# Last block of an attention, expert and convolution kernel: one conv tap on ScalarE, the gate product on VectorE, output tiles spread over a batch's jobs

## The chip, the cores and the metric

One core of a Trainium2 chip runs the program. The metric is the device time in microseconds (us), the median of three runs of the same program. One further execution was recorded by the hardware profiler; all durations below come from it.

## The reference, cut to what matters

Three stages run one after the other: attention, a mixture of experts, and a gated feed-forward block with a convolution along the sequence. The change touches only the last one:

```python
def _moe2_ref(x, w_in, conv_w, w_out):          # x 4 x 576 x 512, w_in 512 x 1024, conv_w 3 x 1024, w_out 1024 x 512
    h = np.maximum(x @ w_in, 0.0)
    hp = zero-pad h by one row at both ends of the sequence
    for k in range(3):
        conv_out += conv_w[k][None, None, :] * hp[:, k:k + S, :]
    gate = 1.0 / (1.0 + np.exp(-conv_out))
    return h * gate @ w_out
```

## The kernel before, in words

The last block works on B = 4 batches of S = 576 tokens. D = 512 is KD = 4 blocks of 128, F = 1024 is KF = 8 blocks. Its unit of work is a **job**: one batch and one block f of 128 hidden channels, 32 jobs in all, job j being batch j // 8 and block j % 8. Each matrix product is done in three matmuls of fp32r operands (high x high, high x low, low x high), so each operand exists as a high part, written by a copy, and a low part, the difference.

What a job runs, engine by engine:

- TensorE (`tensor_block`): 24 matmuls of 288 columns (L1301: two halves of 288 tokens, 4 blocks of D, 3 products) into one of two `wide_bank`s. Ahead of them, where the job has one due, it transposes a token tile (L1283, `turn`).
- ScalarE (`scalar_block`): the high part of a due token tile (L1380), the ReLU out of `wide_bank` into `h_pad` (L1402), the sigmoid of the job before (L1385), and the high part of the gated result of two jobs before (L1393, `g_highs`).
- VectorE (`vector_block`): the low part of a due token tile (L1334, `x2_lows`), the scaling by the expert weight of the tile due two jobs later (L1328, `scale`), the three taps of the convolution (L1358 for the first, L1360 twice), then the low part of the gated result of two jobs before (L1341, `g_lows`).
- GpSimd (`pool_block`): gathers of token tiles by indirect DMA (L1261), and the product of `h_pad` and the gate (L1275), in place in `conv`.

Tokens come in 20 tiles, five for a batch (the fifth has 64 rows). The five of batch 0 are all due at job 0; tile 5(b + 1) + f - 2 is due at the blocks f = 2 to 6 of batch b (`due`). TensorE and ScalarE handle a tile at its job, VectorE scales it two jobs earlier.

**Output tiles.** The result is also computed by tiles of 128 tokens, 18 in all, each 24 matmuls of 512 columns (L1313) into one of two `row_bank`s; ScalarE copies each to `out_sb` (L1417) and issues its store. `outputs(b)` gives the tiles that follow the last job of batch b: none behind batch 0, five behind batch 1, four behind batch 2 and nine behind batch 3. The gated results lie in `g_tr`, a ring of two batches, so the first `g_highs` of batch b waits until the tiles of batch b - 2 have been computed. At the end of every batch VectorE and ScalarE also drain the pipeline: sigmoid, product, high and low parts of the last two jobs.

**Order.** Each engine runs its own list in the order written, with semaphores in between. TensorE may run ahead: `above(pe, hp_ready, j - 1)` lets job j start once the ReLU of job j - 2 is done. `h_pad` and `conv` have three buffers; the ReLU waits for the product of three jobs before, the taps for the low part of three jobs before. At the start of the block ScalarE waits for `pad_ready`, behind three clears of whole `h_pad` buffers on GpSimd (L1268); VectorE scales all five tiles and only then computes the first low part; TensorE starts job 0 when all five low parts are there.

Of the kernel before, what the change touches and what calls it, by code (L numbers as in the profile page):

```python
# [7 lines left out]
P = 128  # L8
F32 = mybir.dt.float32
# [717 lines left out]
def mixture(nc, ctx, sems, region, identity, attend, x_rows, y_sorted, w_gate, w_local, w1, w2, w_in, conv_w, w_out, out):  # L727
# [499 lines left out]
    x2_ready, x2_turned, x2_high, x2_low = sem("x2_ready"), sem("x2_turned"), sem("x2_high"), sem("x2_low")  # L1227
    pad_ready, in_done, hp_ready, conv_part, conv_done = sem("pad_ready"), sem("in_done"), sem("hp_ready"), sem("conv_part"), sem("conv_done")
    gate_ready, gated_ready, g_high, g_low = sem("gate_ready"), sem("gated_ready"), sem("g_high"), sem("g_low")
# [27 lines left out]
    def pool_block(pool):  # L1257
        pool.wait_ge(y_stored, 16 * SLOTS)
        def gather(t):
            above(pool, x2_turned, t - TB + 1)  # L1260
            pool.indirect_dma_start(out=y_tok[t % TB][0:rows_of(t), :], out_offset=None, in_=y_sorted,  # L1261
                                    in_offset=bass.IndirectOffsetOnAxis(ap=place_i[0:rows_of(t), t:t + 1], axis=0))\
                .then_inc(gathered[t % TB], 16)

        for t in range(TB):
            gather(t)
        for n in range(len(h_pad)):
            last = nc.gpsimd.memset(h_pad[n][:, :], 0.0)  # L1268
        last.then_inc(pad_ready, 1)
        for j in range(JOBS):  # L1270
            for t in due(j):
                if t + TB < T:
                    gather(t + TB)
            pool.wait_ge(gate_ready, j + 1)
            nc.gpsimd.tensor_tensor(conv[j % 3][:, :], h_pad[j % 3][:, K // 2:K // 2 + S], conv[j % 3][:, :],  # L1275
                                    ALU.mult).then_inc(gated_ready, 1)

    def tensor_block(pe):
# [10 lines left out]
        for j in range(JOBS):  # L1289
            b, f = j // KF, j % KF  # L1290
            for t in due(j):
                turn(t)
            if f == 0:
                pe.wait_ge(x2_low, TB * (b + 1))
            above(pe, hp_ready, j - 1)
            for half in range(2):
                at = b * S % SPAN + half * HALF
                for kb in range(KD):
                    col = kb * F + f * P
# [5 lines left out]
            last.then_inc(in_done, 1)  # L1305
            if f == KF - 1 and b:
                for t in outputs(b):
                    pe.wait_ge(g_low, (last_batch(t) + 1) * KF)
                    above(pe, out_ready, outs - 1)
                    lo, hi = ring_at(t)  # L1310
                    for kb in range(KF):
                        for a, w in PARTS:
                            last = nc.tensor.matmul(row_bank[outs % 2][:, :], g_tr[:, a, kb, lo:hi],  # L1313
                                                    ring[:, 0, 2 + w, kb * D:(kb + 1) * D],
                                                    start=kb == 0 and (a, w) == PARTS[0],
                                                    stop=kb == KF - 1 and (a, w) == PARTS[-1])
                    last.then_inc(out_done, 1)
                    outs += 1

    def vector_block(dve):  # L1320
# [16 lines left out]
        def g_lows(j):  # L1337
            b, f = j // KF, j % KF
            at = b * S % SPAN
            dve.wait_ge(g_high, j + 1)  # L1340
            V.tensor_tensor(g_tr[:, 1, f, at:at + S], conv[j % 3][:, :], g_tr[:, 0, f, at:at + S].bitcast(F32),  # L1341
                            ALU.subtract).then_inc(g_low, 1)

        for t in due(0):
            scale(t)
        for j in range(JOBS):
            f = j % KF
            for t in due(j):
                x2_lows(t)
            for t in due(j + 2) if j + 2 < JOBS else []:  # L1350
                scale(t)
            dve.wait_ge(hp_ready, j + 1)
            above(dve, g_low, j - 2)
            h, c = h_pad[j % 3], conv[j % 3]
            for k in range(K):
                w = conv_col[:, k * KF + f:k * KF + f + 1]
                if k == 0:
                    ins = V.tensor_scalar(c[:, :], h[:, 0:S], w, None, ALU.mult)  # L1358
                else:
                    ins = V.scalar_tensor_tensor(c[:, :], h[:, k:k + S], w, c[:, :], ALU.mult, ALU.add)  # L1360
                if k < K - 1:
# [3 lines left out]
            ins.then_inc(conv_done, 1)  # L1365
            if f >= 2:
                g_lows(j - 2)
            if f == KF - 1:
                g_lows(j - 1)
                g_lows(j)  # L1370

    def scalar_block(act):
# [10 lines left out]
        def sigmoid(j):  # L1383
            act.wait_ge(conv_done, j + 1)
            nc.scalar.activation(conv[j % 3][:, :], conv[j % 3][:, :], ACT.Sigmoid).then_inc(gate_ready, 1)  # L1385

        def g_highs(j):
# [4 lines left out]
            act.wait_ge(gated_ready, j + 1)  # L1392
            nc.scalar.activation(g_tr[:, 0, f, at:at + S], conv[j % 3][:, :], ACT.Copy).then_inc(g_high, 1)  # L1393

        act.wait_ge(pad_ready, 1)
        for j in range(JOBS):
            b, f = j // KF, j % KF
            for t in due(j):
                x2_highs(t)
            act.wait_ge(in_done, j + 1)  # L1400
            above(act, gated_ready, j - 2)
            nc.scalar.activation(h_pad[j % 3][:, K // 2:K // 2 + S].rearrange("p (a c) -> p a c", a=2),  # L1402
                                 wide_bank[j % 2][:, :, 0:HALF], ACT.Relu).then_inc(hp_ready, 1)
            if f:
                sigmoid(j - 1)
            if f >= 2:
                g_highs(j - 2)
            if f == KF - 1:
                sigmoid(j)
                g_highs(j - 1)  # L1410
                g_highs(j)
            if f == KF - 1 and b:
                for t in outputs(b):
                    if outs >= 2:
                        act.wait_ge(out_stored[outs % 2], 16 * (outs // 2))
                    act.wait_ge(out_done, outs + 1)
                    nc.scalar.activation(out_sb[outs % 2][:, :], row_bank[outs % 2][:, :], ACT.Copy).then_inc(out_ready, 1)  # L1417
                    act.wait_ge(out_ready, outs + 1)
                    act.dma_start(out.rearrange("b s d -> (b s) d")[t * P:(t + 1) * P, :], out_sb[outs % 2][:, :])\
                        .then_inc(out_stored[outs % 2], 16)  # L1420
                    outs += 1
        for n in range(2):
# [87 lines left out]
```

## Time and profile before

| | us |
|---|---|
| median of 3 runs | 824.08 |
| the runs | 819.39, 824.08, 825.88 |
| the profiled execution | 820.95 |
| its span, first to last instruction | 819.2 |
| the last block in that span, from its first gather | 579.4 to 819.2 |

The span is on the clock of the rows below: 0 is the first instruction. A profiled execution's own time is 1.75 us more than its span. TensorE is busy for 750.6 us of the span (92%), VectorE 455.4 (56%), GpSimd 413.8 (51%), ScalarE 285.5 (35%). The engines are called PE (TensorE matmul), PEld (its weight loads), DVE (VectorE), ACT (ScalarE), POOL (GpSimd).

### The profile page before, as it was taken

The numbers are of one execution on the slowest core, as the hardware profiler recorded it, in microseconds if no ns is written. First come the engines' busy times: TensorE is split into PE (matmuls) and PEld (weight loads), VectorE is DVE, ScalarE is ACT, GpSimd is POOL, SyncE is SP. The second block draws the span as 40 slices with busy tenths as digits, with TensorE's granted clock in tenths as the row PEclk, the third lists the DMA queues.
The fourth block names the chain that finished last, engine by engine and source line by source line (L and its number), as shares of the span: only waits on it lengthen the run. The fifth ranks groups of instructions, "written<-read, shape, count | busy, mean of one in ns | idle before, by whom it ended". The sixth has DMA issues, their size and how long they took to land.

```text
span 819.2 us, 14852 instructions
## 1 busy us (share of the span) xinstructions
PE 750.6 (92%) x4920; PEld 614.1 (75%) x4920; DVE 455.4 (56%) x1018; ACT 285.5 (35%) x575; POOL 413.8 (51%) x453
## 2 busy tenths in 40 slices
PE   5399999999974999999999999999397999999998
PEld 2267777777753788888888888887296988979786
DVE  3357776777766454454454454453379971956900
ACT  3267776866631011321111311100144432523411
POOL 6448989889803738764644674400534430322300
PEclk9889999999985999999999999999699899999999
DMA  8855786757314376433344444200311111010011
GB/s 174 269 134 141 181 255 157 194 139 174 98 39 150 103 240 236 167 129 129 116 148 148 181 150 146 78 26 27 113 42 33 37 48 39 1 40 14 1 65 51
DMA packets 97910, 94.43 MB, mean 115 GB/s; under 512 B 61980, under 2 KB 71732, under 8 KB 97844
## 3 DMA queue, kind: packets, MB, share of 16 engines
q1 hardware_dynamic: 79604, 47.87, 21.6%
q10 hardware_dynamic: 14768, 34.38, 11.8%
q0 software_dynamic: 3472, 11.28, 4.6%
q8 instruction: 44, 0.72, 0.4%
q14 instruction: 22, 0.18, 0.1%
HBM read 77.44 MB, written 16.06 MB: 114 GB/s over the span
## 4 chain that ended last, share of the span: by engine, by line
PE 76%; DVE 15%; issue 2%; DMA 2%; SPq 2%; ACT 2%; POOL 1%; POOLq 0%; DVEq 0%; ACTq 0%
PE wide_bank L1121 17%; PE row_bank L1134 17%; PE row_bank L1313 8%; PE turn_ps L313 5%; DVE conv L1360 5%; PE score_ps L285 5%; PE turn_ps L410 5%; PE wide_bank L1301 4%; DVE conv L1358 3%; PE turn_ps L371 3%; PE wide_bank L1145 2%; PE score_ps L279 2%; PE turn_ps L290 2%; DVE g_tr L1341 2%; PE bank L1102 1%
## 5 line engine op out<-in xcount | busy, mean ns | idle before, releaser
L845 POOL TENSOR_TENSOR ring<-raw_w,ring 128x2048 fp32r<-128x2048 f32 x30 | 137.8, 4614 | 86.0 <-ACT ring L835 86.0
L1121 PE MATMUL wide_bank<-ring,xs_tr 128*128 x600 | 145.3, 398 | 2.6 <-DVE xs_tr L1172 2.6
L1134 PE MATMUL row_bank<-ring,h_tr 128*128 x600 | 143.3, 394 | 1.9 <-DVE h_tr L1192 1.9
L835 ACT ACTIVATE ring<-raw_w 128x2048 fp32r<-128x2048 f32 x36 | 67.3, 1908 | 222.8 <-DMA raw_w<-in_moe_w_dram 193.8
L1121 PEld LDWEIGHTS wide_bank<-ring,xs_tr 128*128 128x128 f32 x600 | 112.5, 191 | 25.9 <-issue 3.2
L1134 PEld LDWEIGHTS row_bank<-ring,h_tr 128*128 128x128 f32 x600 | 110.9, 188 | 24.8 <-issue 2.1
L1301 PE MATMUL wide_bank<-x_tr,ring 128*128 128x288 f32 x768 | 109.7, 302 | 1.3 <-DVE x_tr L1334 1.3
L1275 POOL TENSOR_TENSOR conv<-h_pad,conv 128x576 f32<-128x576 f32 x32 | 48.1, 1503 | 122.1 <-ACT conv L1385 122.0
L1301 PEld LDWEIGHTS wide_bank<-x_tr,ring 128*128 128x128 f32 x768 | 105.9, 194 | 2.1 <-DVE x_tr L1334 1.7
L1313 PE MATMUL row_bank<-ring,g_tr 128*128 128x512 f32 x432 | 99.3, 390 | 3.0 <-ACT out_sb L1417 3.0
L1313 PEld LDWEIGHTS row_bank<-ring,g_tr 128*128 128x128 f32 x432 | 80.7, 188 | 20.8 <-DVE g_tr L1341 4.2
L655 ACT ACTIVATE prob<-score,row_min 128x128 f32<-128x128 f32 (+2 forms) x144 | 83.4, 581 | 10.7 <-DVE row_min L510 10.4
L510 DVE CUSTOM_DVE_ANT_0 score<-score_ps,bias 128x128 f32<-128x128 f32 (+2 forms) x144 | 71.8, 516 | 16.2 <-POOL bias L212 8.1
L1197 DVE COPY y_sb<-row_bank 128x512 f32<-128x512 f32 x25 | 17.3, 694 | 102.5 <-PE row_bank L1134 102.5
L1178 DVE TENSOR_SCALAR h_sb<-wide_bank 128x512 f32<-128x512 f32 x50 | 34.6, 692 | 67.6 <-PE wide_bank L1121 67.1
L1360 DVE SCALAR_TENSOR_TENSOR conv<-h_pad,conv_col,conv 128x576 f32<-128x576 f32 x64 | 60.0, 937 | 2.3
L1358 DVE TENSOR_SCALAR conv<-h_pad,conv_col 128x576 f32<-128x576 f32 x32 | 32.3, 1010 | 43.1 <-ACT h_pad L1402 42.3
L212 POOL TENSOR_SCALAR bias<-ncum_row,cum_col 128x128 f32<-128x128 f32 (+2 forms) x96 | 45.8, 477 | 19.1 <-DVE row_min L510 18.2
L285 PE MATMUL score_ps<-k_tr,q_tr 64*128 64x128 f32 (+3 forms) x256 | 50.9, 496 | 2.8 <-DVE row_min L510 1.0
L313 PE MATMUL turn_ps<-identity,prob 128*128 128x128 f32 x320 | 52.4, 288 | 0.0
L1036 POOL DMA_INDIRECT x_slots<-x_rows,token_of x25 | 23.9, 957 | 54.6 <-DVE token_of L1002 31.5
L220 POOL TENSOR_TENSOR ncum_diag<-ncum_row,mask 128x1024 f32<-128x1024 f32 (+2 forms) x17 | 37.9, 2232 | 21.9 <-DMA ncum_tail<-cum_rows 17.5
(176 smaller groups left out, 1008.3 us busy)
## 6 DMA issues: line engine op xcount, KB each, us to landing
raw_w<-in_moe_w_dram ACTq DMA_DIRECT2D x12, 2048.0 KB, 10.1
ncum_row<-cum_rows SPq DMA_DIRECT2D x15, 576.0 KB, 4.1
raw_w<-in_moe_w_dram SPq DMA_DIRECT2D x4, 2048.0 KB, 9.0
y_sorted<-y_sb SPq DMA_DIRECT2D x25, 256.0 KB
ncum_tail<-cum_rows SPq DMA_DIRECT2D x32, 144.0 KB, 4.5
out_dram<-out_sb ACTq DMA_DIRECT2D x18, 256.0 KB, 2.0
q_nat<-in_q_dram SPq DMA_DIRECT2D x32, 128.0 KB, 4.0
v_nat<-in_v_dram SPq DMA_DIRECT2D x32, 128.0 KB, 2.5
```

The costliest lines, as they stand in the source:

```text
L285: nc.tensor.matmul(out[:, hh, 0:(i + 1) * P], q_tr[u][at, i * P:(i + 1) * P], k_tr[u][at, 0:(i + 1) * P], start=True, stop=True).then_inc( ...
L313: last = nc.tensor.transpose(bank[:, at + j * P:at + (j + 1) * P], prob[unit(p, n) % 4][:, j * P:(j + 1) * P], identity[:, :])
L510: nc.vector.tensor_tensor_reduce(out=o, in0=a, in1=b, scale=1.0, scalar=3.0e38, op0=ALU.add, op1=ALU.min, accum_out=row_min[:, at % 4:at % ...
L655: nc.scalar.activation(prob[at % 4][:, 0:w], score[at % 3][:, 0:w], ACT.Exp, bias=row_min[:, at % 4:at % 4 + 1], scale=-1.0, accum_out=row ...
L835: nc.scalar.activation(high, whole, ACT.Copy).then_inc(high_ready, 1)
L845: nc.gpsimd.tensor_tensor(low, whole, high.bitcast(F32), ALU.subtract).then_inc(low_ready, 1)
L1121: last = nc.tensor.matmul(h_bank[:, half, :], xs_tr[:, a, kb, :], ring[:, bass.ds(n, 1), b, at:at + FH].rearrange("p a c -> p (a c)"), sta ...
L1134: last = nc.tensor.matmul(y_bank[:, :], h_tr[:, a, kb, :], ring[:, bass.ds(n, 1), 2 + b, kb * D:(kb + 1) * D].rearrange("p a c -> p (a c)" ...
L1301: last = nc.tensor.matmul(wide_bank[j % 2][:, half, 0:HALF], ring[:, 0, w, col:col + P], x2_tr[:, x, kb, at:at + HALF], start=kb == 0 and ...
L1313: last = nc.tensor.matmul(row_bank[outs % 2][:, :], g_tr[:, a, kb, lo:hi], ring[:, 0, 2 + w, kb * D:(kb + 1) * D], start=kb == 0 and (a, w ...
L1358: ins = V.tensor_scalar(c[:, :], h[:, 0:S], w, None, ALU.mult)
L1360: ins = V.scalar_tensor_tensor(c[:, :], h[:, k:k + S], w, c[:, :], ALU.mult, ALU.add)
```

## The change

Five things, all in the last block.

1. The middle tap becomes the first step of the convolution and goes to ScalarE, as a copy with a scale per partition (`middle_tap`), right behind the ReLU. VectorE adds the other two taps. `conv` gets a fourth buffer, and the wait for the low part (now of four jobs before) moves to `middle_tap`.
2. The gate product goes from GpSimd to VectorE (`gated`), one job late, between the taps and `g_lows`.
3. The drain at the end of each batch goes; there is one, at the end of the block.
4. `outputs(j)` is asked at each job. A tile belongs to the batch of its last token. Batch 1 computes four tiles behind its blocks 3, 4, 6, 7; batch 2 five behind 2, 4, 5, 6, 7; batch 3 four behind 3, 5, 7, 7, and five more behind the last job. ScalarE copies them out one job later.
5. At the start, VectorE computes each low part between the scales (`scale` of tile t + 1, then `x2_lows` of tile t). TensorE starts the first half of job 0 with three tiles and transposes tiles 3 and 4 behind it. GpSimd clears only the two edge columns of each `h_pad`, and ScalarE waits for that at the first middle tap.

```diff
-    conv = [sb(f"conv{n}", [P, S], where=region) for n in range(3)]
+    conv = [sb(f"conv{n}", [P, S], where=region) for n in range(4)]
...
-    def outputs(b):
-        return [t for t in range(NT) if first_batch(t) == b - 1 or (b == B - 1 and first_batch(t) == B - 1)]
+    def outputs(j):
+        b, f = j // KF, j % KF
+        tiles = [t for t in range(NT) if last_batch(t) == b - 1]
+        behind = (3, 5, KF - 1, KF - 1) if b == B - 1 else (3, 4, 6, 7) if len(tiles) == 4 else (2, 4, 5, 6, 7)
+        return [t for t, at in zip(tiles, behind) if at == f] + [t for t in range(NT) if j == JOBS - 1 and last_batch(t) == B - 1]
...
         for n in range(len(h_pad)):
-            last = nc.gpsimd.memset(h_pad[n][:, :], 0.0)
+            nc.gpsimd.memset(h_pad[n][:, 0:K // 2], 0.0)
+            last = nc.gpsimd.memset(h_pad[n][:, K // 2 + S:K - 1 + S], 0.0)
...
-            pool.wait_ge(gate_ready, j + 1)
-            nc.gpsimd.tensor_tensor(conv[j % 3][:, :], h_pad[j % 3][:, K // 2:K // 2 + S], conv[j % 3][:, :],
-                                    ALU.mult).then_inc(gated_ready, 1)
...
+            before = [t for t in due(j) if j == 0 and t * P >= HALF]
             for t in due(j):
-                turn(t)
-            if f == 0:
-                pe.wait_ge(x2_low, TB * (b + 1))
+                if t not in before:
+                    turn(t)
             above(pe, hp_ready, j - 1)
             for half in range(2):
                 at = b * S % SPAN + half * HALF
+                if half:
+                    for t in before:
+                        turn(t)
+                if f == 0:
+                    pe.wait_ge(x2_low, TB * b + (TB if half else -(-HALF // P)))
...
-            if f == KF - 1 and b:
-                for t in outputs(b):
+            for t in outputs(j):
...
+        def gated(j):
+            dve.wait_ge(gate_ready, j + 1)
+            V.tensor_tensor(conv[j % 4][:, :], h_pad[j % 3][:, K // 2:K // 2 + S], conv[j % 4][:, :], ALU.mult).then_inc(gated_ready, 1)
+
+        scale(0)
         for t in due(0):
-            scale(t)
+            if t + 1 < TB:
+                scale(t + 1)
+            x2_lows(t)
...
-            dve.wait_ge(hp_ready, j + 1)
-            above(dve, g_low, j - 2)
-            h, c = h_pad[j % 3], conv[j % 3]
+            dve.wait_ge(conv_begun, j + 1)
+            h, c = h_pad[j % 3], conv[j % 4]
             for k in range(K):
...
+                if k == K // 2:
+                    continue
...
-            if f >= 2:
+            if j:
+                gated(j - 1)
+            if j >= 2:
                 g_lows(j - 2)
-            if f == KF - 1:
-                g_lows(j - 1)
-                g_lows(j)
+        gated(JOBS - 1)
+        g_lows(JOBS - 2)
+        g_lows(JOBS - 1)
...
+        def middle_tap(j):
+            k, f = K // 2, j % KF
+            act.wait_ge(hp_ready, j + 1)
+            above(act, g_low, j - 3)
+            if j == 0:
+                act.wait_ge(pad_ready, 1)
+            nc.scalar.activation(conv[j % 4][:, :], h_pad[j % 3][:, k:k + S], ACT.Copy, scale=conv_col[:, k * KF + f:k * KF + f + 1])\
+                .then_inc(conv_begun, 1)
...
         for j in range(JOBS):
             b, f = j // KF, j % KF
             for t in due(j):
                 x2_highs(t)
...
+            relu(j)
+            middle_tap(j)
+            if j:
+                sigmoid(j - 1)
+            if j >= 2:
+                g_highs(j - 2)
+            if j:
+                out_copies(j - 1)
+        sigmoid(JOBS - 1)
+        g_highs(JOBS - 2)
+        g_highs(JOBS - 1)
+        out_copies(JOBS - 1)
```

## Rows read from the trace of the kernel before

**Rows 1.** Waits of PE in the last block: us in total, times, longest

```profile
PE bank L1283 <- DVE y_tok L1328: 14.3, 6, 7.0
...
PE row_bank L1313 <- ACT out_sb L1417: 3.0, 3, 2.0
PE wide_bank L1301 <- DVE x_tr L1334: 1.3, 2, 0.9
```

**Rows 2.** Timeline of PE: start, us, line, shapes, count [idle before <- releaser]

```profile
593.33 7.95 PE L1301 MATMUL wide_bank<-x_tr,ring 128*128 128x288 f32 x48 [0.93 <-DVE x_tr L1334]
...
604.72 0.60 PE L1283 MATMUL bank<-identity,y_tok 128*128 128x128 f32 x4
...
608.33 0.60 PE L1283 MATMUL bank<-identity,y_tok 128*128 128x128 f32 x4
...
635.30 1.12 PE L1283 MATMUL bank<-identity,y_tok 128*128 128x128 f32 x4 [4.96 <-DVE y_tok L1328]
636.07 5.49 PE L1301 MATMUL wide_bank<-x_tr,ring 128*128 128x288 f32 x24
...
739.11 25.60 PE L1301 MATMUL wide_bank<-x_tr,ring 128*128 128x288 f32 x192
...
777.62 38.36 PE L1313 MATMUL row_bank<-ring,g_tr 128*128 128x512 f32 x168 [2.01 <-ACT out_sb L1417]
```

**Rows 3.** Timeline of a job without a due tile, DVE and POOL

```profile
762.09 1.77 DVE L1358 TENSOR_SCALAR conv<-h_pad,conv_col 128x576 f32<-128x576 f32 x1
762.11 1.43 POOL L1275 TENSOR_TENSOR conv<-h_pad,conv 128x576 f32<-128x576 f32 x1 [2.82 <-ACT conv L1385]
...
763.89 1.67 DVE L1360 SCALAR_TENSOR_TENSOR conv<-h_pad,conv_col,conv 128x576 f32<-128x576 f32 x2
...
765.48 0.75 DVE L1341 TENSOR_TENSOR g_tr<-conv,g_tr 128x576 fp32r<-128x576 f32 x1
...
766.34 1.77 DVE L1358 TENSOR_SCALAR conv<-h_pad,conv_col 128x576 f32<-128x576 f32 x1
```

**Rows 4.** Single lines: ns of one as min/median/max, first and last start

```profile
L1358 DVE TENSOR_SCALAR conv<-h_pad,conv_col x32: 502/520/1774, 598.8 to 770.6; 128x576 f32<-128x576 f32 x32
...
L1385 ACT ACT_TABLE_LOAD  x1: 1283/1283/1283, 602.0 to 602.0; - x1
...
L1328 DVE TENSOR_SCALAR y_tok<-y_tok,weight x20: 468/484/1723, 582.6 to 708.3; 128x512 f32<-128x512 f32 x16, 64x512 f32<-64x512 f32 x4
...
L1341 DVE TENSOR_TENSOR g_tr<-conv,g_tr x32: 746/752/1514, 609.0 to 777.0; 128x576 fp32r<-128x576 f32 x32
```

**Rows 5.** Groups by line and shape, last block: busy us, mean ns | idle before

```profile
L1393 ACT ACTIVATE g_tr<-conv 128x576 fp32r<-128x576 f32 x32 | 21.5, 673 | 3.8 <-POOL conv L1275 3.8
L1402 ACT ACTIVATE h_pad<-wide_bank 128x576 f32<-128x576 f32 x32 | 20.7, 651 | 36.1 <-PE wide_bank L1301 36.1
...
L1334 DVE TENSOR_TENSOR x_tr<-bank,x_tr 128x512 fp32r<-128x512 f32 x14 | 9.6, 685 | 1.7 <-ACT x_tr L1380 1.6 <-issue 0.2
```

**Rows 6.** Timeline of the block's start

```profile
583.24 1.09 PE L1283 MATMUL bank<-identity,y_tok 128*128 128x128 f32 x4 [7.03 <-DVE y_tok L1328]
...
585.36 1.64 POOL L1268 MEMSET h_pad<- 128x578 f32 x3
585.57 2.11 DVE L1328 TENSOR_SCALAR y_tok<-y_tok,weight 128x512 f32<-128x512 f32 x2 [0.97 <-DMA y_tok<-y_sorted,place_i]
587.04 1.09 ACT L1380 ACTIVATE x_tr<-bank 128x512 fp32r<-128x512 f32 x2 [66.51 <-POOL h_pad L1268]
```

**Rows 7.** Stretches of the start: us, busy (x count) by engine, PEclk, DMA, GB/s

```profile
594.30:595.30 1.00, 1.00 (x6) 1.00 (x6) 0.00 (x0) 0.00 (x0) 0.00 (x0) 0.50 0.57 201
...
596.30:597.30 1.00, 1.00 (x10) 1.00 (x9) 0.00 (x0) 0.00 (x0) 0.00 (x0) 1.00 0.00 0
```

**Rows 8.** Timeline of ACT in the output tiles of the end

```profile
810.64 0.60 ACT L1417 ACTIVATE out_sb<-row_bank 128x512 f32<-128x512 f32 x1 [4.84 <-PE row_bank L1313]
...
816.08 0.60 ACT L1417 ACTIVATE out_sb<-row_bank 128x512 f32<-128x512 f32 x1 [4.84 <-PE row_bank L1313]
```

More of the change, by code:

```diff
@@ L1305, in tensor_block @@
             last.then_inc(in_done, 1)
-            if f == KF - 1 and b:
-                for t in outputs(b):
[L1308 to L1318, printed above, removed]
+            for t in outputs(j):
+                pe.wait_ge(g_low, (last_batch(t) + 1) * KF)
+                above(pe, out_ready, outs - 1)
+                lo, hi = ring_at(t)
+                for kb in range(KF):
+                    for a, w in PARTS:
+                        last = nc.tensor.matmul(row_bank[outs % 2][:, :], g_tr[:, a, kb, lo:hi],
+                                                ring[:, 0, 2 + w, kb * D:(kb + 1) * D],
+                                                start=kb == 0 and (a, w) == PARTS[0],
+                                                stop=kb == KF - 1 and (a, w) == PARTS[-1])
+                last.then_inc(out_done, 1)
+                outs += 1
     def vector_block(dve):
@@ L1384, in sigmoid @@
             act.wait_ge(conv_done, j + 1)
-            nc.scalar.activation(conv[j % 3][:, :], conv[j % 3][:, :], ACT.Sigmoid).then_inc(gate_ready, 1)
+            nc.scalar.activation(conv[j % 4][:, :], conv[j % 4][:, :], ACT.Sigmoid).then_inc(gate_ready, 1)
         def g_highs(j):
@@ L1392, in g_highs, with relu, out_copies @@
             act.wait_ge(gated_ready, j + 1)
-            nc.scalar.activation(g_tr[:, 0, f, at:at + S], conv[j % 3][:, :], ACT.Copy).then_inc(g_high, 1)
-        act.wait_ge(pad_ready, 1)
+            nc.scalar.activation(g_tr[:, 0, f, at:at + S], conv[j % 4][:, :], ACT.Copy).then_inc(g_high, 1)
+        def relu(j):
+            act.wait_ge(in_done, j + 1)
+            above(act, gated_ready, j - 2)
+            nc.scalar.activation(h_pad[j % 3][:, K // 2:K // 2 + S].rearrange("p (a c) -> p a c", a=2),
+                                 wide_bank[j % 2][:, :, 0:HALF], ACT.Relu).then_inc(hp_ready, 1)
+        def middle_tap(j):
[6 more added lines that the diff above has]
+                .then_inc(conv_begun, 1)
+        def out_copies(j):
+            nonlocal outs
+            for t in outputs(j):
+                if outs >= 2:
+                    act.wait_ge(out_stored[outs % 2], 16 * (outs // 2))
+                act.wait_ge(out_done, outs + 1)
+                nc.scalar.activation(out_sb[outs % 2][:, :], row_bank[outs % 2][:, :], ACT.Copy).then_inc(out_ready, 1)
+                act.wait_ge(out_ready, outs + 1)
+                act.dma_start(out.rearrange("b s d -> (b s) d")[t * P:(t + 1) * P, :], out_sb[outs % 2][:, :])\
+                    .then_inc(out_stored[outs % 2], 16)
+                outs += 1
         for j in range(JOBS):
@@ L1399, in scalar_block @@
                 x2_highs(t)
[L1400 to L1404, printed above, removed]
+            relu(j)
+            middle_tap(j)
+            if j:
                 sigmoid(j - 1)
-            if f >= 2:
+            if j >= 2:
                 g_highs(j - 2)
[L1408 to L1421, printed above, removed]
+            if j:
[4 more added lines that the diff above has]
+        out_copies(JOBS - 1)
         for n in range(2):
```

13 lines of the change are left out of this document (5 added, 8 removed).

## The prediction

> **What bounds the kernel now.** I read the list of waits first. In the last block TensorE waits 14.3 us for VectorE's scaling of token tiles (7.03 of it at the first transpose), 1.3 for the low parts of tokens that job matmuls read (0.93 of it at 593.33), and 3.0 for ScalarE's copies of output tiles [rows 1, 2, 6]. So from the first job's matmuls at 593.33 on, TensorE is idle for about 7 + 0.4 + 3.0 = 10.4 us; the rest of the block is TensorE's own work. The reader is to see that the block is bound by TensorE in its output stretches, and by VectorE where it runs jobs only.
>
> TensorE's timeline gives its prices [rows 2]. Eight jobs without a due tile take 25.6 us: 3.2 each. From one transposed tile to the next, at 604.72 and 608.33, it is 3.61: a due tile adds 0.41. An output tile is the step between two copies of the end, (816.08 - 810.64) = 5.44 [rows 8]. One long wait stands out: 4.96 us up to 635.30 for a scaled tile, and the job behind it takes 5.49 instead of 3.2 and a little of pipeline [rows 2]. The granted clock tells the same in another place: 0.50 (1.2 GHz) at 594.3, right after the sparse transposes, 1.00 (2.4 GHz) at 596.3 after two us of dense matmuls [rows 7]. So I read that job as one at the low clock, and that one wait costs 5.0 and then 2.1 for the job and 0.5 for its transposes (1.12 against 0.60, [rows 2]), 7.6 in all.
>
> Why is VectorE late there? Its timeline of one job: first tap at 762.09, next job's first tap at 766.34, so 4.25 us for a job without a due tile, against TensorE's 3.2 [rows 3]. The first tap takes 1.77 in it, while GpSimd's product runs from 762.11 for 1.43 [rows 3]; alone it takes 0.50 [rows 4]. So 1.27 us of each such job is a blocked first tap. In batch 0 a job with a due tile adds its low part (0.69, [rows 5]) and a scaling (0.48, the median of [rows 4]).
>
> The Trainium skill ("SBUF — State Buffer", Who interferes with whom) says why: VectorE and GpSimd share a port pair that one instruction holds whole; a `tensor_scalar` in its two-port mode contends with any GpSimd instruction, an instruction with two SBUF inputs only with one that reads SBUF. The trace agrees for the first tap (1.77 against 0.50). The same rule speaks against hoping for more: the new product has two SBUF inputs, but what GpSimd has left are gathers, and low parts of that form stood at 0.75 beside them.
>
> **The change part by part.**
>
> *VectorE.* Removed: the first tap, 1.77 blocked or 0.50 free. Added: the product, a tensor_tensor over the same 128x576 as the low part. The trace has it on GpSimd only; bounds are 0.66 (the step of back-to-back low parts is under their 0.75) and 1.51, the slowest low part [rows 4]. I take 0.70, since nothing that blocked them is left. A plain job becomes two taps (1.67), product (0.70), low part (0.70), about 3.1 us, for 4.25 before. That is just below TensorE's 3.2. A job of batch 0 with a due tile: 3.1 + 0.6 + 0.5 = 4.2, against TensorE's 3.61, so VectorE falls behind by 0.6 in each of jobs 2 to 4, by 0.1 in 5 and 6 (nothing to scale), and regains 0.1 in job 7.
>
> *ScalarE.* Added: a copy of 128x576 with a scale, 32 times. The copy without one takes 0.67 [rows 5]; bounds 0.6 (its step back to back) and 1.0; I take 0.70. The skill's page "ScalarE: Activation LUTs" has a pointer operand adding some 93 ns; by it the tap would take 0.76, which changes nothing here. A plain job on ScalarE: ReLU 0.65, tap 0.70, high part 0.67 [rows 5], the sigmoid of the same shape counted like it, 0.69, = 2.7; with a due tile 0.55 more (two in 1.09, [rows 6]) = 3.3; both under TensorE's job. Behind the tap in its queue wait the sigmoid, the high part and the copies; all of these have a job's slack. The tap's own wait (low part of four jobs before) ended long ago. The tap lies on the chain ReLU to taps, so each job's result is 0.2 later than with a free first tap, which matters only where TensorE waits for that chain.
>
> *Batch 0 walked through*, T being the end of job 0's matmuls. TensorE by its own pace finishes job 9 at T + 9 x 3.2 + 5 x 0.41 = T + 30.9. Tile 10 must then be transposed, whose scaling is the first thing in VectorE's job 8. VectorE: job 2 begins at about T + 7.3 (job 1's matmuls end at T + 3.2; then ReLU 0.65, tap 0.70, the one table load 1.28 [rows 4] and sigmoid 0.69 of job 0, and its product 0.70), then 3 x 4.2 + 2 x 3.7 + 3.1 = 23.1, so job 8 begins at T + 30.4 and tile 10 is scaled at T + 30.9 to 31.1. The wait of 4.96 becomes about 0.3, and without it the clock stays at its high level. At job 11 the first output tile needs the last low part of batch 0, done at about T + 38.0; TensorE is there at T + 38.4. From then on TensorE has 5.44 us of outputs in more than half the jobs, and VectorE's 31 us a batch stand against TensorE's 49: it is no bound any more.
>
> *Outputs.* No work is removed: 18 tiles before and after. What goes are the waits at the batch ends for copies, 0.5 + 0.5 + 2.0 = 3.0 [rows 1, 2], and 0.5 + 0.8 or so for scaled tiles in batches 1 and 2 (part of the 7). One wait is new: tile 4 lies behind block 2 of batch 2 (job 18) and needs the low part of job 15, which VectorE computes in its job 17. From the end of job 16's matmuls the chain through jobs 16 and 17 reaches that low part 7.9 us later, while TensorE runs job 17 and job 18, 6.8 us. So 1.2 us of wait. Behind it ScalarE waits for the same tile's matmuls (its ring slot) before the high part of job 16, some 5 us; the high parts and ReLU behind it come late, but TensorE has the tile (5.44) and job 19 to do meanwhile, and job 20 needs only the ReLU of 18, issued ahead of that wait. I cost it at nothing; if this cover is gone it costs up to 4 us. The last five tiles need the low part of job 31, 6.5 us after its matmuls; two tiles, 10.9 us, stand between. A copy one job later has the other bank as cover.
>
> *Start.* ScalarE's first high part started at 587.04, when the clears ended, though its bank was ready at 583.24 + 1.09 = 584.33 [rows 6]. VectorE then scaled tiles up to 588.4 before the first low part. In the new order, tile by tile: high 0 at 584.35, low 0 at 585.0 to 585.7; tile 2 scaled by 586.2 (its gather landed at 585.57 [rows 6]), transposed at the low clock (1.09) by 587.4, high 588.0, low 588.7. Job 0 starts at 588.85, not 593.33: 4.5 earlier. But its first half then runs at the low clock (12 x 0.24 = 2.9), the transposes of tiles 3 and 4 and their parts take till 594.6, and the second half ends at 596.3 (high clock) or 597.6 (low). I take 597.1. Before, the ReLU of job 0 began at 598.13 and so T was 598.05. Gain 1.0, bounds 0.4 and 2.0. GpSimd's gathers no longer stand in its list behind products; they came in time before.
>
> **The sum**, for the profiled execution. T 597.1; 31 jobs and 15 due tiles: 31 x 3.2 + 15 x 0.41 = 105.3; 18 x 5.44 = 97.9; waits 0.3 + 1.2; refilling TensorE's pipeline behind a few short waits 0.5. Last matmul ends at 802.3. Behind it as before: copy from 816.08 to the span's end 819.2, 3.1. Span 805.4, which is 13.8 less. The parts: 10.4 of waits and 2.6 of low clock go, 1.0 at the start, 0.6 of refills, against 1.5 of new waits, is 13.1; the rest is rounding. With 1.75 about the span the execution would be 807.2, against 820.95. The three runs of before lie at 819.39 to 825.88 with a median 3.1 above the profiled one, so their median minus 13.8 is 810.3. I predict 810.
>
> **Rivals.** (A) *The relief does not come.* The taps or the product are still slowed, by gathers or because 0.70 is 1.5, the slowest low part. For: such slow ones exist [rows 4]. Against: the median is 0.75. Then a plain job takes 3.9 and a due one 5.0, VectorE reaches job 8 about 6 us later, and TensorE waits 6 and runs a job at the low clock, 2.6: 819. (B) *A better one:* the second half of job 0 runs at the high clock and there is no wait at job 18: 806. It lies inside the range. (C) *Other waits:* ScalarE's 5 us behind tile 4 reaches TensorE (4), or a wait at job 10 is 2 to 3 and lowers the clock: 814 to 816. (D) *Slower:* the copy of an interleaved tile now stands behind the next job's ReLU, tap, sigmoid and high part. If TensorE had to wait for it, each of the 13 interleaved tiles would cost 0.65 + 0.70 + 0.69 + 0.67 + 0.60 = 3.3 us, and such waits could drop the clock as at 635.30. 13 x 3.3 = 43, less the 14 gained: 853. It decides where ScalarE is more than a whole job late, since with two banks a tile needs the copy of the one before the last; against it, ScalarE has 2.7 to 3.9 us of work for a job of 3.2 to 9. If only the five tiles of batch 2 waited, with two jobs at the low clock, it would be 5 x 3.3 + 5 - 14, some 7 slower, 831; that is the price I give it.
>
> The Trainium skill ("TensorE: Matmul & The Clock Gate") warns that idle gaps between bursts bring the low clock back; the trace agrees, as the job behind the wait up to 635.30 took 5.49 for 3.2 [rows 2]. By that rule fewer gaps are worth more than their length, and the new wait of 1.2 us is the one to watch.
>
> **How the numbers follow.** Forecast with its variants (B, and most of C) 0.80; more of C 0.07; A 0.09; D 0.04. Range 803 to 817: 803 is T 1.1 earlier, no new waits and the lowest of the three runs as base; 817 takes in C and part of A, and the spread of the runs. What a measurement of this kernel can tell from no change is about 1%, 8.2 us: faster than 815.8 has 0.86, within 0.10, slower 0.04.
>
> **What would show it right or wrong.** Right: no GpSimd product; taps at 0.82 each, the product at 0.7; VectorE's plain job at 3.1; no wait over 1.5 us on TensorE behind job 0, one of about 1 us at job 18; PEclk 1.00 at every slice behind the start; T at 597. Wrong: a wait of several us at tiles 10 or 11, a clock of 0.50 behind it, products at 1.4, waits for `out_sb` in batch 2, or a scalar tap over 1 us.

## The result, and the profile after

The changed kernel takes 810.65 us (median of 4 runs, 807.38 to 815.19) against 824.44 (819.39 to 825.88, 4 runs): a ratio of 0.9846, 95% interval 0.9805 to 0.9886. That is 13.8 us or 1.5% less, and the interval does not reach 1.

The profiled execution took 815.19, only 5.8 less than the one of before, since its last block began later: the first gather of tokens is at 586.33, not 579.37, in code that the change does not touch. Two times are therefore used below that leave this out. The **block** is the span minus the start of the first gather: 819.2 - 579.37 = 239.8 before, 813.4 - 586.33 = 227.1 after. It falls into **T**, up to the first ReLU (18.8 before, 18.55 after), and the **rest** (221.1 before, 208.5 after).

TensorE's timeline of the changed kernel in the block (answers to [rows 2]):

```profile
595.75 3.25 PE L1309 MATMUL wide_bank<-x_tr,ring 128*128 128x288 f32 x12 [1.41 <-DVE x_tr L1341]
598.79 1.67 PE L1286 MATMUL bank<-identity,y_tok 128*128 128x128 f32 x8
601.59 6.43 PE L1309 MATMUL wide_bank<-x_tr,ring 128*128 128x288 f32 x36 [1.13 <-DVE x_tr L1341]
...
635.64 0.60 PE L1286 MATMUL bank<-identity,y_tok 128*128 128x128 f32 x4
...
642.88 5.63 PE L1320 MATMUL row_bank<-ring,g_tr 128*128 128x512 f32 x24
...
690.43 5.72 PE L1320 MATMUL row_bank<-ring,g_tr 128*128 128x512 f32 x24 [1.37 <-DVE g_tr L1348]
...
771.98 38.27 PE L1320 MATMUL row_bank<-ring,g_tr 128*128 128x512 f32 x168
```

The wait of 4.96 us for tile 10 is gone: the transpose at 635.64 has nothing in brackets. The first output tile (642.88) waits for nothing either. One wait is left, 1.37 us before tile 4. The list of TensorE's waits from the first job's end on is one line:

```profile
PE row_bank L1320 <- DVE g_tr L1348: 1.4, 1, 1.4
```

The same waits came to 10.3 us before [rows 1, 2]. The groups of the last block, with the columns of [rows 5]:

```profile
L1371 DVE SCALAR_TENSOR_TENSOR conv<-h_pad,conv_col,conv 128x576 f32<-128x576 f32 x64 | 52.3, 817 | 58.5 <-ACT conv L1420 57.2
L1420 ACT ACTIVATE conv<-h_pad,conv_col 128x576 f32<-128x576 f32 x32 | 24.9, 778 | 1.0
L1348 DVE TENSOR_TENSOR g_tr<-conv,g_tr 128x576 fp32r<-128x576 f32 x32 | 24.1, 752 | 3.4 <-ACT g_tr L1406 3.3
L1353 DVE TENSOR_TENSOR conv<-h_pad,conv 128x576 f32<-128x576 f32 x32 | 24.0, 752 | 0.3 <-ACT conv L1398 0.3
```

VectorE's product takes 0.752 us, the tap on ScalarE 0.778, and the two taps left on VectorE 0.817 in the mean. VectorE's idle time before its taps, 57 us, waits for ScalarE's tap, which follows TensorE: VectorE no longer sets the pace of the block. Its steps in batch 0:

```profile
628.06 1.67 DVE L1371 SCALAR_TENSOR_TENSOR conv<-h_pad,conv_col,conv 128x576 f32<-128x576 f32 x2
...
629.64 0.75 DVE L1353 TENSOR_TENSOR conv<-h_pad,conv 128x576 f32<-128x576 f32 x1
...
630.31 0.75 DVE L1348 TENSOR_TENSOR g_tr<-conv,g_tr 128x576 fp32r<-128x576 f32 x1
...
630.98 1.67 DVE L1371 SCALAR_TENSOR_TENSOR conv<-h_pad,conv_col,conv 128x576 f32<-128x576 f32 x2
...
633.91 0.48 DVE L1335 TENSOR_SCALAR y_tok<-y_tok,weight 128x512 f32<-128x512 f32 x1
```

From 628.06 to 630.98 is a plain job of 2.92 us; it was 4.25 [rows 3]. (An instruction starts before the one ahead of it is recorded as ended, so the step from one to the next is shorter than its length: 0.67 for the product's 0.75.) The last line scales tile 10, done at 634.39; TensorE takes the tile up at 635.64.

Where the 7 us ahead of the block come from is seen in part in the page's groups of the expert stage:

```profile
L1121 PE MATMUL wide_bank<-ring,xs_tr 128*128 x600 | 145.7, 399 | 8.8 <-POOL ring L845 6.1
```

TensorE waited 6.1 us there for low parts of weights, which the same line of before did not show. GpSimd computes these low parts behind gathers of tokens in its list, and it came to the first of them 6.2 us later. The timelines around it, first of before, then two lines of the changed kernel:

```profile
313.44 9.19 POOL L845 TENSOR_TENSOR ring<-raw_w,ring 128x2048 fp32r<-128x2048 f32 x2
```
```profile
319.61 9.04 POOL L845 TENSOR_TENSOR ring<-raw_w,ring 128x2048 fp32r<-128x2048 f32 x2
...
328.79 7.09 PE L1121 MATMUL wide_bank<-ring,xs_tr 128*128 x24 [6.09 <-POOL ring L845]
```

In its list of gathers (L1036) GpSimd waited 20.9 us for earlier gathers to land before the change, and 27.7 us in the changed kernel, by the same code. The eleven kernels run below, all with this code ahead of the block too, began the block between 579.1 and 588.4, and the same wait goes with it: where TensorE waited 3.0 to 6.1 us for these low parts, the block began at 584.9 to 588.4 (six of the thirteen profiles), where it waited 0 to 1.8 us, at 579.1 to 583.1 (the other seven). This scatter is most of that of the total times, and it is why the experiments are read by T and rest.

### The profile page after: what moved, and what is told of

It is laid out like the page before. It is cut to its first block, busy times and chain, and to the rows that moved or that the text cites. A ratio compares the mean times of both kernels' runs of the same rounds, so it can differ in the third digit from the quotient of the medians.

```text
span 813.4 us, 14854 instructions
## 1 busy us (share of the span) xinstructions
PE 749.1 (92%) x4920; PEld 613.8 (75%) x4920; DVE 427.9 (53%) x1018; ACT 307.3 (38%) x607; POOL 363.5 (45%) x424
## 4 chain that ended last, share of the span: by engine, by line
PE 81%; DMA 6%; SPq 3%; DVE 3%; POOL 3%; issue 2%; ACT 1%; ACTq 0%; POOLq 0%; DVEq 0%
PE row_bank L1134 14%; PE wide_bank L1121 14%; PE wide_bank L1309 12%; PE row_bank L1320 12%; PE turn_ps L313 5%; PE turn_ps L410 5%; PE score_ps L285 5%; DMA x_slots<-x_rows,token_of 5%; PE turn_ps L371 3%; POOL ring L845 2%; PE score_ps L279 2%; PE wide_bank L1145 2%; SPq L125 2%; PE turn_ps L290 2%; PE turn_ps L420 1%
## 5 line engine op out<-in xcount | busy, mean ns | idle before, releaser
L655 ACT ACTIVATE prob<-score,row_min 128x128 f32<-128x128 f32 (+2 forms) x144 | 83.1, 579 | 10.8 <-DVE row_min L510 10.3
L1371 DVE SCALAR_TENSOR_TENSOR conv<-h_pad,conv_col,conv 128x576 f32<-128x576 f32 x64 | 52.3, 817 | 58.5 <-ACT conv L1420 57.2
L1266 POOL DMA_INDIRECT y_tok<-y_sorted,place_i x20 | 20.0, 1000 | 107.2 <-PE bank L1286 54.0
L1036 POOL DMA_INDIRECT x_slots<-x_rows,token_of x25 | 23.9, 954 | 60.4 <-DVE token_of L1002 31.2
L212 POOL TENSOR_SCALAR bias<-ncum_diag,cum_col 128x128 f32<-128x128 f32 x128 | 47.3, 372 | 1.6
```

Source lines behind the costliest of these rows:

```text
L212: return nc.gpsimd.tensor_scalar(out, row, col, 1.0, ALU.add, ALU.mult)
L655: nc.scalar.activation(prob[at % 4][:, 0:w], score[at % 3][:, 0:w], ACT.Exp, bias=row_min[:, at % 4:at % 4 + 1], scale=-1.0, accum_out=row ...
L1371: ins = V.scalar_tensor_tensor(c[:, :], h[:, k:k + S], conv_col[:, k * KF + f:k * KF + f + 1], c[:, :], ALU.mult, ALU.add)
```

## The experiments

Each is an edit of the changed kernel, with one profiled execution. The rest repeats well: 208.5 and 208.55 in the changed kernel's two, 208.6 in e6 and e7, which differ from it at the start alone. TensorE's 36 matmuls from the second half of job 0 on took 5.05, 6.4 or 7.8 us (the last experiment says why); where they took 7.8, 1.3 us of that lies in the rest.

| kernel | block | T | rest | those 36 |
|---|---|---|---|---|
| before | 239.8 | 18.8 | 221.1 | - |
| changed | 227.1 | 18.55 | 208.5 | 6.43 |
| e1 product on GpSimd | 230.2 | 18.65 | 211.5 | 7.77 |
| e2 tap on VectorE | 230.3 | 18.6 | 211.6 | 7.78 |
| e3 both | 232.9 | 17.2 | 215.7 | 5.04 |
| e4 output tiles bunched | 225.2 | 17.1 | 208.1 | 5.05 |
| e5 tile 4 a job later | 224.2 | 17.2 | 207.0 | 5.05 |
| e6 old start | 227.4 | 18.8 | 208.6 | - |
| e7 idle matmuls at the start | 223.4 | 14.8 | 208.6 | 5.05 |
| e8 more work on VectorE | 233.3 | 17.25 | 216.0 | 5.05 |
| e9 both old engines, bunched | 237.6 | 17.1 | 220.5 | 5.05 |
| e10 e5 and e7 | 221.6 | 14.6 | 207.0 | 5.05 |
| e11 changed, again | 225.8 | 17.25 | 208.55 | 5.05 |

**e1: the product back on GpSimd.**

```diff
             for t in due(j):
                 if t + TB < T:
                     gather(t + TB)
+            pool.wait_ge(gate_ready, j + 1)
+            nc.gpsimd.tensor_tensor(conv[j % 4][:, :], h_pad[j % 3][:, K // 2:K // 2 + S], conv[j % 4][:, :],
+                                    ALU.mult).then_inc(gated_ready, 1)
...
-            if j:
-                gated(j - 1)
...
```

> The measure is the block's own time, span minus the start of the first gather of tokens: 239.8 us before, 227.1 after. Here only the gate product goes back to GpSimd; the middle tap stays on ScalarE. Theory 1 (the blocked time moves): VectorE's two remaining taps have two SBUF inputs, so GpSimd's product, which reads SBUF, blocks one of them for 1 to 1.4 us in each job; VectorE needs some 3.7 us for a plain job, reaches tile 10 about 4 us late, and the block takes 231 to 234. Theory 2 (only the one-input tap was blocked): taps stay at 0.82, a plain job on VectorE is 2.5 us, and the block takes 226.5 to 227.5.

Measured: block 230.2, just under the range of theory 1, and no wait at tile 10, where 4 us of lag were expected; TensorE waited 0.6 us at tile 9 and 1.9 before tile 4. What VectorE's taps do settles it (groups by line, and a stretch of the timeline):

```profile
L1370 DVE SCALAR_TENSOR_TENSOR conv<-h_pad,conv_col,conv 128x576 f32<-128x576 f32 x64 | 79.7, 1246 | 54.1 <-ACT conv L1416 52.7
```
```profile
639.67 1.55 POOL L1281 TENSOR_TENSOR conv<-h_pad,conv 128x576 f32<-128x576 f32 x1 [1.41 <-ACT conv L1394]
639.87 2.83 DVE L1370 SCALAR_TENSOR_TENSOR conv<-h_pad,conv_col,conv 128x576 f32<-128x576 f32 x2
```

Two taps beginning inside GpSimd's product take 2.83 us, not 1.67; over all 64 the mean is 1.246 against 0.817. So theory 1's mechanism holds: the blocking is not a matter of the one-input tap. That is the Trainium skill's rule ("SBUF — State Buffer", Who interferes with whom) for an instruction with two SBUF inputs beside a GpSimd instruction that reads SBUF, and the trace agrees (1.246 us against 0.817). On the taps it costs 2 x 0.43 = 0.86 us a job; I had counted 1 to 1.4. The groups of all of VectorE's instructions in the block show that it falls on scalings and low parts as well. They are busy 31.5 us more in e1 than the same instructions in the changed kernel, and 32.9 more in the kernel before (its first tap set against the free one of e2): about 1.0 us for each of the 32 products in both, whichever instruction stands beside them. Less the 1.3 of low clock the rest is 210.2, 1.7 over the changed kernel.

**e2: the tap back on VectorE.**

```diff
-            dve.wait_ge(conv_begun, j + 1)
+            dve.wait_ge(hp_ready, j + 1)
+            above(dve, g_low, j - 3)
...
+            V.tensor_scalar(c[:, :], h[:, k:k + S], conv_col[:, k * KF + f:k * KF + f + 1], None, ALU.mult).then_inc(conv_part, 1)
...
-            middle_tap(j)
```

> Only the middle tap goes back to VectorE (as its first tap, a tensor_scalar); the product stays on VectorE too, so GpSimd computes nothing. Theory 1 (no GpSimd product, no blocking): the first tap takes 0.5, a plain job on VectorE 3.5 and one with a due tile 4.7; TensorE waits about 2 us at tile 10; block 229 to 230 without a fall of the clock, 231 to 232 with one. Theory 2 (the first tap is slow of itself): it stays at 1.3 to 1.8, a plain job takes 4.3 or more, block 235 or more.

The groups of the first tap, in the kernel before and in e2:

```profile
L1358 DVE TENSOR_SCALAR conv<-h_pad,conv_col 128x576 f32<-128x576 f32 x32 | 32.3, 1010 | 43.1 <-ACT h_pad L1402 42.3
```
```profile
L1372 DVE TENSOR_SCALAR conv<-h_pad,conv_col 128x576 f32<-128x576 f32 x32 | 16.5, 517 | 44.8 <-ACT h_pad L1418 44.8
```

The same instruction that averaged 1.010 us in the kernel before takes 0.517 with GpSimd's product away. Theory 2 falls. The block was 230.3, and no low clock followed the waits. TensorE waited 1.12 us at tile 10, less than the 2 expected; rest 211.6, less 1.3 of low clock 210.3, 1.8 over the changed kernel.

**e3: both back**, the two edits together.

> Tap on VectorE and product on GpSimd, as before the change; the start, the order of the output tiles, the missing drains and the four buffers stay. Theory 1 (the division of the work among the engines brings over half of the gain): a plain job on VectorE is back at 4.25, TensorE waits 3 us or more at tile 10 and then runs a job at the low clock, block 233 to 236. Theory 2 (spreading the output tiles brings the gain): block 228 to 230.

Rest 215.7: 7.2 over the changed kernel, four times what either edit costs alone. TensorE's timeline and its stretches (PEclk is the first number behind the counts of POOL):

```profile
632.99 0.72 PE L1289 MATMUL bank<-identity,y_tok 128*128 128x128 f32 x4 [2.18 <-DVE y_tok L1338]
633.40 4.97 PE L1312 MATMUL wide_bank<-x_tr,ring 128*128 128x288 f32 x24
...
690.28 7.32 PE L1323 MATMUL row_bank<-ring,g_tr 128*128 128x512 f32 x24 [2.29 <-DVE g_tr L1351]
```
```profile
692.00:694.00 2.00, 2.00 (x6) 1.63 (x5) 1.93 (x4) 0.00 (x0) 0.00 (x0) 0.50 0.00 0
```

The wait at tile 10 is back with 2.18 us (3 were expected), and the job behind it takes 4.97 instead of 3.43: the granted clock fell. The same behind the wait of 2.29 before tile 4: 7.32 for 5.6, with the clock at 0.50. In the changed kernel the wait of 1.37 was followed by 5.72. So a small excess of VectorE's time over TensorE's pace costs little, as in e1 and e2 (1.7 and 1.8), and a larger one costs the waits and, behind them, the clock: of the 7.2 us some 3.7 are waits and 3.3 low clock, by my estimate from the timelines of e3 and of the changed kernel. Theory 1 holds; the block was 232.9, just under its 233.

**e4: the output tiles bunched again.**

```diff
-        behind = (3, 5, KF - 1, KF - 1) if b == B - 1 else (3, 4, 6, 7) if len(tiles) == 4 else (2, 4, 5, 6, 7)
+        behind = (7, 7, 7, 7) if len(tiles) == 4 else (2, 7, 7, 7, 7)
...
-            if j:
-                out_copies(j - 1)
+            if j < JOBS - 1:
+                out_copies(j)
```

> The changed kernel with the output tiles of a batch behind its last job again (tile 4 alone stays at job 18, where the ring needs it) and their copies in the same job. No drains. Theory 1 (with VectorE relieved the place of the tiles is worth little): block 227 to 229, TensorE waits under 3 us behind job 0. Theory 2 (spreading brings the gain): block 232 or more, with waits of several us at the first jobs of batches 1 and 2.

Rest 208.1, 0.4 *less* than with the tiles spread, 0.25 of it a shorter wait before tile 4 (1.12). The block, 225.2, lies below the expected 227 to 229 because T was 17.1 here. With VectorE relieved, spreading the output tiles brings nothing: theory 1.

**e9: both old engines and the tiles bunched**, e3 and e4 together.

> Tap on VectorE and product on GpSimd as before the change, and the output tiles of a batch behind its last job. With the old engines alone the rest was 215.7, with the tiles bunched alone 208.1 (208.5 in the changed kernel). Theory 1 (the place of the tiles matters once VectorE is slower than TensorE's jobs, as eight jobs in a row then let its lag grow): rest 219 to 224. Theory 2 (place and engines act independently): rest 215 to 216.5.

Rest 220.5, within 0.6 of the kernel before (221.1). Theory 1 holds. VectorE's lag now grows over whole batches, and TensorE waits at tiles 9, 10, 12, 13 and 14, before tile 4 (2.29, with a low clock behind it) and at the end for a copy (1.39). Three of them:

```profile
629.97 0.81 PE L1289 MATMUL bank<-identity,y_tok 128*128 128x128 f32 x4 [2.20 <-DVE y_tok L1338]
640.13 0.66 PE L1289 MATMUL bank<-identity,y_tok 128*128 128x128 f32 x4 [1.16 <-DVE y_tok L1338]
...
644.76 0.66 PE L1289 MATMUL bank<-identity,y_tok 128*128 128x128 f32 x4 [0.81 <-DVE y_tok L1338]
```

The four kernels make a table of the rest:

| | tiles spread | tiles bunched |
|---|---|---|
| old engines | 215.7 | 220.5 |
| new engines | 208.5 | 208.1 |

With the tiles bunched the new engines bring 12.4 us; spreading on top brings -0.4. With the old engines spreading would have brought 4.8. Both edits go after the same loss, and the engines take all of it. What e9 still has of the change (no drains, a fourth buffer, tile 4's place) makes 0.6 to the kernel before, but this is a difference of larger parts. The kernel before has no wait before tile 4, which stood behind batch 1 there; in e9 that wait and the low clock behind it cost 4.0 us. On the other side its wait at tile 10 is 2.20, where it was 4.96. The drain lies just ahead of that tile's scaling in the kernel before (timeline of DVE):

```profile
632.47 2.37 DVE L1341 TENSOR_TENSOR g_tr<-conv,g_tr 128x576 fp32r<-128x576 f32 x2 [0.66 <-ACT g_tr L1393]
634.76 0.48 DVE L1328 TENSOR_SCALAR y_tok<-y_tok,weight 128x512 f32<-128x512 f32 x1
```

From the end of the low part ahead of these lines, at 631.81, it held VectorE for 2.95 us. So part of the wait of 4.96 was the drain and not the pace of the jobs. What the drains' removal is worth with the new engines, no run here tells.

**e8: more work on VectorE.** A maximum over the gate ahead of each product, into a column that nothing reads.

```diff
...
+            V.tensor_reduce(dump[:, j:j + 1], conv[j % 4][:, :], AX.X, ALU.max)
```

> The changed kernel with one more instruction on VectorE in each job, ahead of the product: a maximum over the 576 columns of the gate, into a column that nothing reads, some 0.65 us. Theory 1 (VectorE has no slack up to job 11, its limit there, and enough behind): a plain job on VectorE takes 3.6 to 3.8; TensorE waits 3 to 5 us around tile 10 and 1.3 to 2 us more before tile 4; rest 213 to 218, the upper end where the clock falls. Theory 2 (VectorE has slack all along): rest 208.5 to 210.5.

It took 0.746 us a piece. TensorE waited 2.27 at tile 10 (3 to 5 were expected) and 2.43 before tile 4, and the clock fell behind both: 4.74 for the job, 7.32 for the tile. Rest 216.0, 7.5 over the changed kernel for 0.75 us a job, about the same as e3 and within the range of theory 1. VectorE's slack in the changed kernel is real but small, the 1.25 us between the scaling of tile 10 and its use.

**e5: tile 4 a job later.**

```diff
-        behind = (3, 5, KF - 1, KF - 1) if b == B - 1 else (3, 4, 6, 7) if len(tiles) == 4 else (2, 4, 5, 6, 7)
+        behind = (3, 5, KF - 1, KF - 1) if b == B - 1 else (3, 4, 6, 7) if len(tiles) == 4 else (3, 4, 5, 6, 7)
```

> Three numbers from now on: the block (span minus the start of the first gather of tokens), T (first ReLU minus that start) and the rest (span minus the first ReLU). The changed kernel has 227.1, 18.55 and 208.5; T moved between 17.1 and 18.7 in runs with the same start. This is the changed kernel with tile 4 one job later: batch 2 computes its five tiles behind blocks 3, 4, 5, 6, 7. Theory 1: the wait of 1.37 us before tile 4 goes and nothing takes its place, rest 207.0 to 207.4. Theory 2 (ScalarE's wait for the ring slot, then a job longer, reaches TensorE through the ReLU): a new wait of 1 to 4 us one or two jobs later, rest 208.5 to 211.

Theory 1: no wait behind job 0, rest 207.0, that is 1.5 less. ScalarE's wait for the ring slot, 5.05 us in the changed kernel and 7.0 here, reaches no matmul in either.

**e6: the old start.**

```diff
-        scale(0)
         for t in due(0):
-            if t + 1 < TB:
-                scale(t + 1)
+            scale(t)
+        for t in due(0):
             x2_lows(t)
...
-            before = [t for t in due(j) if j == 0 and t * P >= HALF]
+            before = []
...
```

The whole buffers are cleared again too, and ScalarE waits for it.

> The changed kernel with the start of before: all five scales ahead of the low parts, whole buffers cleared, ScalarE behind the clears, job 0 in one piece. Before had T 18.8. Theory 1 (the early first half runs at the low clock and leaves a gap, so the new start is worth 0.2 us when the clock stays low for the second half and 1.5 when it doesn't): T 18.6 to 18.9, rest 208 to 209. Theory 2 (with VectorE relieved, the old start would be as good): T 17.5 or less.

T 18.8, rest 208.6: theory 1. The start is worth 0.2 us beside a run like the profiled one, 1.5 beside one like e11.

**e7: idle matmuls at the start.**

```diff
+        fill = (28, 2, 3, 5, 0, 3)
+        def keep_busy(n):
+            for _ in range(n):
+                nc.tensor.matmul(row_bank[1][:, :], ring[:, 0, 0, 0:P], ring[:, 0, 0, 0:D], start=True, stop=True)
...
+        keep_busy(fill[0])
...
                     turn(t)
+                    keep_busy(fill[t + 1] if j == 0 else 0)
...
```

> The changed kernel with idle matmuls on TensorE at the block's start, 28 before the first transpose and 2, 3, 5 and 3 behind tiles 0, 1, 2 and 4, into a row bank that nothing reads yet; results are unchanged. Theory 1 (the low clock costs the start some 3 us: two halves of job 0 at 2.9 instead of 1.6, and the transposes): the granted clock is 1.00 through the start, T 14.5 to 15.5, rest 208 to 209, block 223 to 224.5. Theory 2 (VectorE and the gathers set the start, or the idle matmuls stand in the way of the transposes): T 17 or more.

```profile
589.48 1.85 PE L1318 MATMUL wide_bank<-x_tr,ring 128*128 128x288 f32 x12 [0.26 <-DVE x_tr L1350]
...
593.51 5.05 PE L1318 MATMUL wide_bank<-x_tr,ring 128*128 128x288 f32 x36 [0.46 <-DVE x_tr L1350]
```

The first half of job 0 takes 1.85 instead of 3.25, the granted clock is 1.00 in every stretch of the start (580 to 598), and T is 14.8: 3.7 us less than the profiled execution, 2.4 less than e11. The rest is unchanged.

**e10: e5 and e7 together, and e11: the changed kernel again**, timed in the same three rounds.

> The changed kernel with the idle matmuls of the start and tile 4 one job later, the two edits that alone gave T 14.8 and rest 207.0. If they add: T 14.8, rest 207.0, block 221.8, no wait of TensorE over 0.5 us behind job 0; in the timed runs 5 us (3.5 to 6.5) below the changed kernel, ratio to before 0.975 to 0.981. Rival: with TensorE 3.7 us earlier VectorE becomes late again at tile 10, and 1 to 2 us come back.

> The changed kernel once more, unchanged, for a comparison on one chip. Theory 1 (whether the clock rises before the second half of job 0 differs from run to run of the same program): T between 17.1 and 18.7, its rest 208.3 to 208.7 whatever T is, with one wait of 1.4 us before tile 4. Theory 2 (T belongs to the program): T 18.5 again. Ratio to before 0.980 to 0.989.

The parts add: e10 has T 14.6 and rest 207.0, a block of 221.6. In the timed runs it has a median of 805.29 (803.61 to 811.68), e11 809.51 (806.94 to 812.46); the ratios to before are 0.9813 (0.9754 to 0.9872, I had expected up to 0.981) and 0.9828 (0.9779 to 0.9877). The medians are 4.2 us apart, as the block says, but the intervals overlap, since the stages ahead scatter by more: by total time alone e10 is not shown to be faster, by its block it is.

e11 is the changed kernel, and its T is 17.25, not 18.55. Stretches from the second half of job 0 on, first of the profiled execution, then of e11:

```profile
603.00:604.80 1.80, 1.80 (x9) 1.80 (x9) 0.00 (x0) 0.00 (x0) 0.00 (x0) 0.52 0.29 82
604.80:606.80 2.00, 2.00 (x18) 2.00 (x17) 0.43 (x1) 1.43 (x2) 0.00 (x0) 1.00 0.01 4
```
```profile
600.24:602.00 1.76, 1.76 (x13) 1.76 (x14) 0.34 (x1) 0.00 (x0) 0.68 (x1) 1.00 0.70 175
```

The same program ran this half at 0.52 of full clock once and at 1.00 the other time. The first half took 3.25 us both times; the eight transposes behind it took 1.67 in the profiled execution, with the clock at 0.50 throughout, and 1.50 in e11, where the clock rose during them. Theory 1 holds. That the two ran on different chips is not ruled out, but e1 to e4, on one chip and with the same start, show both too: 7.8 in e1 and e2, 5.05 in e3 and e4.

## Why the prediction was right

The forecast was 810 us, the median is 810.65; the change of 13.8 us came out as forecast. That it fits to under 1 us is partly luck: the four runs lie between 807.4 and 815.2, and the profiled execution, for which the sum was made, took 815.19 and not 807.2, for the most part since its block began 7.0 us later. The block itself is the fair test. The forecast for it was 805.4 - 579.4 = 226.0; it took 227.1, and 225.8 in e11. By its steps:

- **The bound.** Right in the main. VectorE paced TensorE in batch 0: e3 gives back 7.2 us with nothing but the engines changed, and with the tiles bunched the engines make 12.4. The prediction gave the whole wait of 4.96 to VectorE's time for a job; about 3 us of VectorE's lateness there was the drain (e9), which its walk through batch 0 rightly left out but never priced.
- **The blocked tap.** Right, and e2 shows it: 1.010 to 0.517 us in the mean when the product leaves GpSimd. The prediction took 1.27 us in each job and on the first tap alone. In the mean it was 0.49 there, and about 1.0 a job over all of VectorE's instructions; e1 shows that taps with two inputs are blocked too.
- **VectorE's job.** Forecast 3.1 plain, measured 2.92; with a due tile 4.2, measured 3.9 to 4.1. Product 0.70, measured 0.752 long with a step of 0.67.
- **ScalarE's tap.** Forecast 0.70, measured 0.778 long with a step of 0.69 to the sigmoid behind it. The Trainium skill's page "ScalarE: Activation LUTs" (What ACT_TABLE_LOAD costs) has some 93 ns more for a pointer operand; by it the length would be 0.76, an estimate, and the trace, with 0.778, nearly agrees. It cost nothing: no wait of TensorE names ScalarE.
- **Tile 10.** Forecast a wait of 0.3, measured none with 1.25 us to spare, because VectorE's jobs are 0.2 shorter than I took them (jobs 2 to 7 took 21.7 us, forecast 23.1).
- **Tile 4.** Forecast a wait of 1.2, measured 1.37, and e5 removes it with 1.5 us. ScalarE's wait behind it, forecast some 5 at no cost: 5.05 and no cost.
- **The end.** Forecast two tiles of cover for the chain of job 31: TensorE goes through seven tiles in 38.27 us without a wait.
- **The start.** Forecast 1.0 us gained, with 0.4 to 2.0 as bounds: 0.2 in the profiled execution, 1.5 in e11. The steps up to the second half of job 0 came as forecast: it began 15.26 us behind the first gather, forecast 15.2. What was left was the clock of that half, as the prediction says, and its length was taken too short: from its first matmul to the ReLU it took 3.29 us at the low clock, forecast 3.0, and 1.91 in e11, forecast 1.7. So 0.2 lies just outside the bounds.
- **The rest.** Forecast 805.4 - 597.1 = 208.3, measured 208.5, 12.6 less than before. Of that 8.9 are waits (10.3 to 1.4) and 2.6 the low clock behind the wait at tile 10; about 1.1 is left for refilling the pipeline, forecast 0.6. The prediction's list of parts, 13.1, was 0.7 short of its own sum, and put this down to rounding.
- **The output tiles.** The prediction gave them the three waits for copies at the batch ends, 3.0 us. Those waits went, but e4 shows that spreading is not what removed them: with new engines and bunched tiles they are gone as well. In e9, with the old engines and no drains, only the last is left, with 1.39 us for 2.01.

Rival A (no relief) falls with e2 and the profile. D (copies behind the next job's work) falls: no wait for `out_sb` is left. C's wait that lowers the clock did not occur here, but e3 and e8 show it as real and close; in e8 0.75 us more a job brings it on.

Open: why the token gathers of the expert stage land later in some executions than in others, which holds up GpSimd's low parts and TensorE behind them; and what removing the drains alone is worth with the new engines.

## What to carry to other kernels

Before spreading or reordering work, ask which engine sets the pace in that stretch: two edits that go after one loss do not add, and here the division of the work between engines took all that spreading the tiles could have brought. A GpSimd instruction beside a saturated VectorE can cost that engine more than doing the work itself: the product added a step of 0.67 us a job to VectorE, and blocking of about 1.0 us a job went (e1). Where run-to-run scatter is larger than an effect, time the stage from a fixed mark of its own.

## What the runs showed of the hardware that I had not expected

- The price of a wait of TensorE is not proportional. Behind 1.1 to 1.9 us the output tile that followed ran at full speed (5.72 to 5.77 in the changed kernel, e1, e2, e4 and e7), and behind the 2.01 us before the last seven tiles of the kernel before [rows 2] the granted clock stayed at 1.00. Behind 2.2 to 2.4 us, in e3, e8 and e9, a tile took 7.32 to 7.37, and a job 4.74 to 4.97 instead of 3.43: 1.3 to 1.8 us on top of the wait, six times out of six.
- The clock rises before the second half of job 0 in one execution of the changed kernel and not in the other. In the nine profiles with the new start and no idle matmuls the 36 matmuls took 5.04 or 5.05 (six kernels' runs), 6.43 (one) and 7.8 (two), a spread of 2.7 us.
- Idle matmuls were worth 2.4 to 3.7 us at a place where real ones come sparsely (e7): 41 of them, in time in which TensorE had nothing else to do.
